# Moving the first span's weight splits from GpSimd to VectorE, with five staging buffers, a later norm and earlier down splits

### What is the reference?

```python
# attention: 4 batches x 8 heads, 576 positions, head_dim 64
scores = where(causal, -1e9, q @ k.T / 8 + cum[:, None] - cum[None, :])   # cum = cumsum(log f)
x = (softmax(scores) @ v)                      # -> (2304, 512)
# first layer, d_ff 1536
xn = x / sqrt(mean(x * x, -1) + 1e-6) * rms_g
x = (silu(xn @ w_gate) * (xn @ w_val)) @ w_out
# second layer, d_ff 2048
out = silu(x @ w_in) @ w_out2                  # all float32
```

### What was edited?

Raw splits, sums splits and the low parts of the next span's B blocks go from GpSimd to VectorE. Staging has five buffers (two in `stage_u`, three in `scratch`), and a list says which unit is split in which cycle or in the down-projection of the first half. The norm of the second span is taken in cycle 3 (it was in cycle 2), with its Newton steps in cycle 4 and the normalising in cycle 5; that of the third span in cycle 8, later in the cycle. GpSimd's squares for the second span are spread over cycles 0 and 1 and the first down-projection. The first two down pieces of every half are rounded by ScalarE and split by GpSimd early in the last cycle, as soon as the first product of the half is made. The outputs of the plain cycles use four rows of `scratch` in turn.

```diff
+STAGES1 = 5
+RAW_IN_CYCLE = {0: (2, 3), 1: (4, 5), 2: (6, 7), 4: (10, 11)}
+SUMS_IN_CYCLE = {0: (0, 1), 1: (2, 3), 2: (4, 5), 3: (8,), 4: (9,), 5: (10, 11)}
+RAW_IN_DOWN, SUMS_IN_DOWN = (8, 9), (6, 7)
+MEAN_CYCLE = {1: 3, 2: 8}
...
         def stage_of(q):
-            if q < UNITS1 and q % 3 == 2:
-                return scratch[:, 0:4, :].rearrange("p a t -> p (a t)")[:, 0:SUMS]
-            return stage_u[:, q % 3 if q < UNITS1 else q % 2, :]
+            if q < UNITS1 and q % STAGES1 >= 2:
+                at = (q % STAGES1 - 2) * SUMS
+                return scratch[:, 0:8, :].rearrange("p a t -> p (a t)")[:, at:at + SUMS]
+            return stage_u[:, q % STAGES1 if q < UNITS1 else q % 2, :]
+        def plain_output(u, i):
+            return scratch[:, 8 + 2 * u + PLAIN_ORDER.index(i) % 2, :]
...
# SyncE, load_unit
-                    wait(sp, sums_split, q - 2)
+                    wait(sp, sums_split, q - STAGES1 + 1)
...
+            def keep_and_load(q):
+                if q + STAGES1 < UNITS1:
+                    load_unit(q + STAGES1)
+                keep_sums(q)
...
# GpSimd, for each half g
                 for k, n in enumerate(CYCLES_OF[g]):
-                    if plain(n):
-                        if n + 1 < PLAIN:
-                            w_raw(2 * n + 2)
-                        w_sums(2 * n)
-                        if n + 1 < PLAIN:
-                            w_raw(2 * n + 3)
-                        w_sums(2 * n + 1)
-                    if norm_next and k < 2:
-                        for c in (0, 1) if k == 0 else (2, 3):
-                            square_sums(span_of(g) + 1, c, slice(0, SPAN))
-                    job(("cycle", n))
                     if n == CYCLES_OF[g][-1]:
                         w_down(PIECE_OF[g])
                         w_down(PIECE_OF[g] + 1)
+                    if n < 2:
+                        square_sums(1, n, slice(0, SPAN))
+                    if g == 2 and k < 2:
+                        for c in (0, 1) if k == 0 else (2, 3):
+                            square_sums(2, c, slice(0, SPAN))
+                    job(("cycle", n))
-                if g % 2 == 1 and g + 1 < NHALF:
-                    x = (g + 1) // 2
-                    xb_lo(x, "B11")
-                    xb_lo(x, "B21")
-                    w_down(PIECE_OF[g] + 2)
-                    xb_lo(x, "B22")
-                    w_down(PIECE_OF[g] + 3)
...
# ScalarE, w_down
                 if c < 2:
-                    act.wait_ge(multiplied, made_before(CYCLES_OF[g][-1]) + 4)
+                    act.wait_ge(multiplied, made_before(CYCLES_OF[g][0]) + 1)
...
# ScalarE, the other cycles
                     m1_copy(n, 1)
+                    if last:
+                        w_down(g, 0)
+                        w_down(g, 1)
...
-                        if last and i in (2, 3):
-                            w_down(g, i - 2)
...
# VectorE
+            def w_raw(q):
+                dve.wait_ge(raw_hi, q + 1)
+                nc.vector.tensor_tensor(raw_place(q, 1), stage_of(q), f32(raw_place(q, 0)), ALU.subtract).then_inc(raw_split, 1)
+            def w_sums(q):
+                dve.wait_ge(sums_hi, q + 1)
+                nc.vector.tensor_tensor(ws[:, 1, :], stage_of(q), f32(ws[:, 0, :]), ALU.subtract).then_inc(sums_split, 1)
...
+            def plain_cycle(n):
+                raws, sums = RAW_IN_CYCLE.get(n, ()), SUMS_IN_CYCLE[n]
+                if n == MEAN_CYCLE[1]:
+                    split_squares(1)
+                for q in raws[0:1]:
+                    w_raw(q)
+                s_sums(sums[0])
+                for q in raws[1:]:
+                    w_raw(q)
                 gate(n, 0)
+                if n != MEAN_CYCLE[1]:
+                    w_sums(sums[0])
                 hid_lo(n, 0, 1)
+                for q in sums[1:]:
+                    s_sums(q)
                 gate(n, 2)
...
+                for q in sums[1:]:
+                    w_sums(q)
                 gate(n, 3)
...
# VectorE, down-projection at the end of a span
-                        for name in ("T1", "T3", "T2", "T4"):
-                            t_sum(x, name)
-                        for name in T_ORDER:
-                            t_lo(x, name)
+                        t_sum(x, "T1")
+                        t_sum(x, "T3")
+                        t_sum(x, "T2")
+                        xb_lo(x, "B11")
+                        t_sum(x, "T4")
+                        xb_lo(x, "B21")
+                        t_lo(x, "T2")
+                        xb_lo(x, "B22")
+                        t_lo(x, "T3")
+                        t_lo(x, "T1")
+                        t_lo(x, "T4")
```

More of the change, by code:

```diff
@@ L118 @@
 UNITS1, UNITS2 = 2 * PLAIN, NF2 // 2
+STAGES1 = 5
[3 more added lines that the diff above has]
+MEAN_CYCLE = {1: 3, 2: 8}
 JOB_SLOTS = [("down", 1)] + [slot for g in range(2, HALVES1) for slot in [("cycle", n) for n in CYCLES_OF[g] if n != PLAIN + 2] + [("down", g)]]
 JOB = {slot: (UNITS1 + j // 2, ("raw", "sums")[j % 2]) for j, slot in enumerate(JOB_SLOTS)}
+BEFORE_MEAN, AFTER_MEAN = JOB["cycle", PLAIN + 1], JOB["down", 2]
 SQUARES_PAIR, SUMS_PAIR, MEAN_PAIR = 5, 10, 11
@@ L164 @@
         for _m in [OUTPUTS[i] for i in PLAIN_ORDER] if plain(_n) else M_ORDER:
-            if _m in ("M7", "C12") and _g < HALVES1 - 2 and _g % 2 == 0 and _n == CYCLES_OF[_g][-1]:
+            if _n in MEAN_CYCLE.values() and _m in ("M4", "C12"):
                 TURNS[_g] += [(_n, "mean", 0), (_n, "mean", 1)]
@@ L318, in build @@
         xt_split = sem("xt_split")
-        unit_in = [sem(f"unit_in{b}") for b in range(3)]
+        unit_in = [sem(f"unit_in{b}") for b in range(STAGES1)]
         raw_hi = sem("raw_hi")
@@ L378, in norm_tmp @@
                 return early_tmp[:, i, :]
-            return (late_sum, late_square)[i][:, :] if i < 2 else scratch[:, 8:10, :].rearrange("p a t -> p (a t)")
+            if i < 2:
+                return (late_sum, late_square)[i][:, :]
+            return scratch[:, 0:2, :].rearrange("p a t -> p (a t)") if span == 1 else scratch[:, 8:10, :].rearrange("p a t -> p (a t)")
         def norm_split(span, part):
@@ L489, in load_unit @@
                     src, a, b = w1, 6 * (q // 2) + q % 2, 6 * (q // 2) + 3 + q % 2
-                    buffer, count = q % 3, q // 3 + 1
-                    wait(sp, sums_split, q - 2)
+                    buffer = q % STAGES1
+                    wait(sp, sums_split, q - STAGES1 + 1)
                     if q == 2:
+                        sp.wait_ge(qk_split, NPAIRS)
+                    elif 2 < q < STAGES1:
                         sp.wait_ge(multiplied, 1)
@@ L495, in load_unit @@
                     src, a, b = w2, 4 * (q - UNITS1), 4 * (q - UNITS1) + 2
-                    buffer, count = q % 2, UNITS1 // 3 + (q - UNITS1) // 2 + 1
+                    buffer = q % 2
                     sp.wait_ge(sums_split, UNITS1 if q < UNITS1 + 2 else q - 1)
@@ L579, in _, with job @@
                     load_cum(p + 2)
[L580 to L584, removed]
-                    if plain(n):
-                        if n + 1 < PLAIN:
-                            keep_raw(2 * n + 2)
-                        keep_sums(2 * n)
-                        if n + 1 < PLAIN:
[L590 to L612, removed]
+            for q in range(2, STAGES1):
+                load_unit(q)
+            def keep_and_load(q):
+                if q + STAGES1 < UNITS1:
+                    load_unit(q + STAGES1)
+                keep_sums(q)
+            def job(slot):
+                if slot in JOB:
+                    q, part = JOB[slot]
                     if part == "raw":
@@ L618, in _ @@
                             load_unit(q + 1)
+            for g in range(NHALF):
+                load_down(g, 0)
+                load_down(g, 1)
+                for n in CYCLES_OF[g]:
+                    for q in RAW_IN_CYCLE.get(n, ()):
+                        keep_raw(q)
+                    for q in SUMS_IN_CYCLE.get(n, ()):
+                        keep_and_load(q)
+                    if n + 1 < NCYC and n + 1 >= PLAIN and n != CYCLES_OF[g][-1]:
+                        load_up(n + 1)
+                    job(("cycle", n))
+                if g == 1:
+                    load_unit(UNITS1)
+                if CYCLES_OF[g][-1] + 1 < NCYC and CYCLES_OF[g][-1] + 1 >= PLAIN:
+                    load_up(CYCLES_OF[g][-1] + 1)
+                load_down(g, 2)
+                load_down(g, 3)
+                if g == 0:
+                    for q in RAW_IN_DOWN:
+                        keep_raw(q)
+                    load_down(g, 4)
+                    keep_and_load(SUMS_IN_DOWN[0])
+                    load_down(g, 5)
+                    keep_and_load(SUMS_IN_DOWN[1])
+                else:
+                    for c in range(4, CHUNKS_OF[g]):
+                        load_down(g, c)
+                job(("down", g))
                 if g >= HALVES1 and g % 2 == 1:
@@ L784, in _ @@
```

(147 more changed lines are left out.)

43 lines of the change are left out of this document (26 added, 17 removed).

### What does the profiler show before the change?

How to read it: one execution, slowest core, us unless ns; L and a number is a source line. 1 busy time by engine, 2 the same in 40 slices (tenths; PEclk the granted TensorE clock), 3 DMA queues, 4 the chain that set the end, 5 groups by cost and what they waited for, 6 DMA issues and landing times.

```text
span 1127.4 us, 16293 instructions
## 1 busy us (share of the span) xinstructions
PE 1012.4 (90%) x5904; PEld 915.5 (81%) x5904; DVE 675.1 (60%) x1221; ACT 451.8 (40%) x970; POOL 398.1 (35%) x283
## 2 busy tenths in 40 slices
PE   6999998866696779999899898999979999899998
PEld 4777766766596779899799898998968889698887
DVE  5777768466364638868868168670583607654261
ACT  4777676322432322443423134252441525333251
POOL 2546633455333545323732424503051120502112
PEclk9999999986898889999899899999999999999999
DMA  7575551344434448665565665632624544263402
GB/s 227 155 230 167 162 154 56 122 168 149 137 106 168 153 174 307 234 225 215 196 240 199 243 260 203 255 149 72 251 61 168 196 158 160 56 242 133 167 28 85
DMA packets 58590, 192.57 MB, mean 171 GB/s; under 512 B 8272, under 2 KB 19024, under 8 KB 52368
## 3 DMA queue, kind: packets, MB, share of 16 engines
q1 hardware_dynamic: 58512, 191.54, 48.2%
HBM read 150.02 MB, written 41.49 MB: 170 GB/s over the span
## 4 chain that ended last, share of the span: by engine, by line
PE 63%; DMA 8%; POOL 8%; DVE 7%; issue 6%; ACT 5%; SPq 2%; DVEq 0%; ACTq 0%; POOLq 0%
PE banks L1528 11%; PE banks L1530 11%; PE banks L1529 11%; PE banks L1659 5%; PE banks L1660 5%; PE banks L1661 5%; PE banks L1442 4%; PE banks L1474 4%; DMA stage_d<-w 4%; PE banks L1413 3%; POOL ws L684 3%; DMA stage_u<-w 2%; POOL wd L709 2%; DVE scratch L1150 1%; PE banks L1416 1%
## 5 line engine op out<-in xcount | busy, mean ns | idle before, releaser
L1528 PE MATMUL banks<-xb,wu 128*128 128x384 f32 x864 | 293.7, 340 | 26.0 <-POOL wu L679 23.5
L1529 PE MATMUL banks<-xb,wu 128*128 128x384 f32 x864 | 292.2, 338 | 0.0
L1530 PE MATMUL banks<-xb,wu 128*128 128x384 f32 x864 | 292.0, 338 | 0.0
L709 POOL TENSOR_TENSOR wd<-stage_d,wd 128x512 fp32r<-128x512 f32 x84 | 117.9, 1407 | 388.7 <-ACT wd L890 388.7
L1528 PEld LDWEIGHTS banks<-xb,wu 128*128 128x128 f32 x864 | 165.1, 191 | 28.3 <-POOL wu L679 24.9
L1529 PEld LDWEIGHTS banks<-xb,wu 128*128 128x128 f32 x864 | 165.2, 191 | 0.2
L1530 PEld LDWEIGHTS banks<-xb,wu 128*128 128x128 f32 x864 | 164.9, 191 | 0.0
L1304 DVE TENSOR_TENSOR hid_main<-scratch,hid_main 128x384 fp32r<-128x384 f32 x144 | 114.0, 806 | 80.7 <-ACT hid_main L954 76.3
L1528 PE MATMUL banks<-hid_main,wd 128*128 128x384 f32 x288 | 102.8, 357 | 40.7 <-POOL wd L709 40.7
L945 ACT ACTIVATE scratch<-scratch 128x384 f32<-128x384 f32 x144 | 75.3, 523 | 127.1 <-DVE scratch L1255 61.7
L890 ACT ACTIVATE wd<-stage_d 128x512 fp32r<-128x512 f32 x84 | 52.5, 625 | 181.0 <-PE banks L1661 97.9
(11 more groups left out here) (162 smaller groups left out, 1794.9 us busy)
## 6 DMA issues: line engine op xcount, KB each, us to landing
wu<-kept SPq DMA_DIRECT2D x48, 1792.0 KB, 9.9
stage_d<-w SPq DMA_DIRECT2D x84, 256.0 KB, 2.7
kept<-ws SPq DMA_DIRECT2D x20, 1024.0 KB, 5.3
qk_raw<-qk_t SPq DMA_DIRECT2D x16, 576.0 KB, 3.5
cum_b<-cum_dram SPq DMA_DIRECT2D x32, 288.0 KB, 5.6
kept<-wu SPq DMA_DIRECT2D x12, 768.0 KB, 3.7
kept<-ws SPq DMA_DIRECT2D x8, 768.0 KB, 4.3
v_sb<-v_p SPq DMA_DIRECT2D x16, 320.0 KB, 4.5
```

Source lines behind the costliest of these rows:

```text
L709: nc.gpsimd.tensor_tensor(wd[:, d % 2, 1, :], stage_d[:, d % 2, :], f32(wd[:, d % 2, 0, :]), ALU.subtract).then_inc(wd_split, 1)
L1528: nc.tensor.matmul(dst, w_hi_part, m_hi, start=start, stop=False)
L1529: nc.tensor.matmul(dst, w_hi_part, m_lo, start=False, stop=False)
L1530: return nc.tensor.matmul(dst, w_lo_part, m_hi, start=False, stop=stop)
```

### What were the times without the change?

| | |
|---|---|
| time, median of 3 | 1129.46 us (1128.92 to 1130.7) |
| profiled execution | 1129.19 us, span 1127.4 us |
| busy over the span | TensorE 1012.4 us (90%), VectorE 675.1 (60%), ScalarE 451.8 (40%), GpSimd 398.1 (35%) |
| 190 to 230 us | TensorE 34.15 us busy of 40, clock 0.96 |
| 230 to 260, 260 to 290, 290 to 320 us | TensorE busy 19.77, 16.43, 24.99 us of 30 each; clock 0.78, 0.78, 0.86; GpSimd 16.21, 14.29, 10.87 |
| 320 to 350, 350 to 380, 380 to 410 us | TensorE busy 30.00, 19.53, 17.82 us; clock 1.00, 0.77, 0.85 |
| 410 to 440 us | TensorE 30.00 us busy of 30 (172 matmuls), clock 0.98 |
| GpSimd low part of a weight unit (L679, 1024 columns; L684, sums) | 2375 ns and 2583 ns, means over the span |
| a 128x384 matmul at full clock | 175 in 30.00 us (320 to 350 us), 0.171 us each |
| 600 to 1000 us, each 100 us | TensorE busy 90.96, 95.96, 92.33, 94.05 us |

### What happened to the run time?

Run time went down by 5.6%.

The kernel took 1066.62 us (median of four runs, 1065.55 to 1068.21) against 1130.08 us for the kernel before in the same measurement: a ratio of 0.944, with a 95% interval of 0.942 to 0.946. It is faster, by 63.5 us.

What follows compares the result with a forecast made beforehand. The first span was taken as bound by a chain of load, ScalarE rounding and GpSimd splits, not by TensorE. 1129.5 - 42 - 17 = 1070, put at 1074 us for VectorE's crowding; range 1054 to 1098.

Steps and rivals of the forecast that it cites:

- 37 us of waits: First span: of TensorE's waits for raw-weight splits (23.5 us), down-piece splits (24.1) and the norm's squares (8.9), some 37 us come back.
- 5 of slow clock: First span: 5 us come back from TensorE's slow clock, 0.77 to 0.86 in five of six stretches from 230 to 410 us.
- 17 of later waits: After 440 us: half of TensorE's 36 us of waits for down splits, mostly at a down-projection's start, goes: 17 us.
- a crowded VectorE: VectorE inherits GpSimd's splits; its crowding raises the forecast from 1070 to 1074 us.
- named the chain: First span: each unit is loaded, rounded on ScalarE and split on GpSimd, twice, before its staging buffer is loaded again.
- the third down piece of the second half: First span: it still loads behind the big weight reload, which keeps a few microseconds of wait.
- 16 us at best and 24 at worst: Plain cycles: VectorE's work per cycle, against 16.4 us of TensorE.
- cycles of 17 to 20 us: Plain cycles of the first span: expected length, against 16.4 us of TensorE's matmuls.
- 1.2 to 2.1: VectorE's 1024-wide splits: 2.1 us beside a busy GpSimd, perhaps 1.2 beside an idle one.
- the rival: VectorE, at 24 us per plain cycle, becomes a longer chain than GpSimd and delays gates: about 1140 us; slower 0.04.
- the third piece load earlier: Down-projections after 440 us: splitting two pieces early lets the third load earlier; later pieces can still be late.
- a burden on VectorE: The remainders of the next span's blocks, also given to VectorE, add to its work in the slower case.

### Why was the prediction right, and where it missed?

The forecast was 1074 us with a range of 1054 to 1098; the kernel took 1066.6. The forecast added up 37 us of waits and 5 of slow clock in the first span and 17 of later waits, and gave back about 4 for a crowded VectorE. The runs showed 33.5, 13.6 (over the whole kernel) and 16.7; VectorE's crowding is the 5.0 us of waits for gates, which the 33.5 already allow for.

**The main cause.** The largest part of the gain is the end of a closed chain: with three staging buffers each unit's load waited for an earlier unit's last split, and GpSimd's list put the split of the newly loaded unit ahead of the next one that would free a buffer. Load, issue, ScalarE and two GpSimd splits together took 27.9 us for two units where TensorE had 16.4 us of matmuls. Five buffers alone, put into the kernel before with every split still on GpSimd and in the old order, brought 36.9 of the 63.5 us and removed all 23.5 us of waits for raw weights. VectorE's splits alone brought 22.3 us and left 10.8 us of those waits; with the whole change in place but these splits on GpSimd the kernel took 1077.45 us against 1066.62, so there they were worth 10.8 us. The prediction named the chain but gave the change of engine and the depth together and did not say which was the larger.

**The waits of the first span: nearly right.** The prediction counted 37 of 56.5 us back; the waits fell to 20.8, so 35.7 came back. Of these 2.2 us lie after 440 us and stand in its later waits as well, so the first span itself gave 33.5. It said that the third down piece of the second half would stay late behind the weight reload: it did, and that wait is 9.9 us, the longest left, where the prediction had said a few microseconds.

**The clock: mis-sized.** The prediction counted 5 us for it, in the first span alone, and had no term for the later halves. Over the same matmuls, TensorE's busy time fell from 352.4 to 345.3 us up to the end of the first span, from 284.7 to 282.5 in the rest of the first layer and from 375.3 to 371.0 in the second: 7.1, 2.3 and 4.3 us. A wait can be followed by a slow stretch, which goes with it. The chain of the kernel after shows one behind the 9.9 us wait (340 to 385 us; L1613 to L1615 are the three passes of a product):

```profile
366.81 0.69 PE banks L1613
367.50 0.32 PE banks L1614
...
370.38 0.32 PE banks L1614
370.70 0.18 PE banks L1615
...
372.12 0.17 PE banks L1614
```

After the wait TensorE takes 0.32 us a matmul, its lower level of 1.2 GHz, and returns to 0.17 us at 370.7 us. The prediction had 8.6 us too few here, more than the 7.4 us by which its forecast was too high. The Trainium skill puts the two levels at 1.2 and 2.4 GHz and ties them to how busy the engine has been (TensorE: Matmul & The Clock Gate, "The HAM clock gate"); the 0.32 and 0.17 us agree, about 1 to 2. The price is not steady: VectorE's splits alone, in the kernel before, took 20.1 us of waits away and the busy time was 1013.8 us, not below 1012.4. And the second layer, with the same 18.6 us of waits, was busy for 375.3, 376.9 and 378.2 us in the kernel before, in that one and in the one with five buffers alone. So single parts of the 13.6 us are known to some 3 us only.

**VectorE as the new limit: over-sized.** The prediction had a plain cycle ask VectorE for 16 us at best and 24 at worst, took contention with GpSimd for the upper end, and expected cycles of 17 to 20 us. In the last five of the six plain cycles VectorE was busy for 7.9 to 14.0 us, and they took 16.6 to 17.4 us, TensorE's own pace. With GpSimd's splits gone most of the contention went too: the 1024-wide splits took 1.22 to 1.26 us, where 1.2 to 2.1 had been expected, and the hidden remainders fell from 1.27 to 0.66 us. With these splits put back on GpSimd and nothing else changed the hidden remainders took 1.18 us again, while the gates, which read one input from TensorE's banks, stayed at 0.55. The Trainium skill gives a formula for a fp32 tensor_tensor, (N + 151) / 0.96 ns (VectorE: DVE Perf Modes, "The TRN2 errata"); an estimate from it for 1024 columns is 1224 ns, and the trace agrees with 1222 for the raw splits. The Trainium skill also says that GpSimd's SBUF interfaces are shared with VectorE, with contention for VectorE instructions that have two SBUF inputs (GPSIMD Engine Reference, "Specifications"); the trace agrees, with 1175 against 658 ns for the remainders and 551 against 552 for the gates. VectorE made TensorE wait only 5.0 us, for gates. So the rival, a longer chain on VectorE and about 1140 us, showed up in these 5.0 us and no further.

**The later halves: right in size by luck, wrong in place and in part of the cause.** The prediction took half of 36 us, 17, as the gain of splitting two down pieces early. The waits fell by 16.7 us, from 37.5 to 20.8. That is luck: it expected half of the waits to go, and in the second layer all 18.6 us went while in the first layer they grew by 2.6, from 17.5 to 20.1. It also expected the early split to let the third piece load earlier. In the first layer's later spans the early split did not help: with the pieces split early TensorE waits 20.1 us in three waits, and with them split late again it waits 18.4 us in eight, because the third piece lands 12 to 13 us after its issue, behind 3.6 MB of weights. With that piece loaded first the kernel took 1050.18 us. In the second layer all 18.6 us of waits went, and the early split is only part of that: with it undone alone 9.9 us returned there (11.0 us of time in all), and with the B blocks' remainders back on GpSimd 5.6 us returned (5.5 us of time). The prediction had no term for the blocks as a gain; it named them only as a burden on VectorE. The other 3.1 us returned in neither run.

**What stays open.** The parts taken one by one (36.9 us for the buffers, 10.8 for VectorE's splits, 11.0 for the early down splits and 5.5 for the blocks) add up to 64.2 us against 63.5. But the first was added to the kernel before and the others were taken from the kernel after, so the sum doesn't show that nothing else counts. With five buffers alone the norm still cost 12.9 us of waits, and those are gone. The norm's place and the staggered order of splits were not run alone, and neither was the kernel before with three buffers and another order of splits, which might open the chain as well. The runs come from three measurements, in which the kernel before took 1130.08, 1129.51 and 1131.64 us, so a difference between two changed kernels can be off by 1 or 2 us.

### What carries over to other kernels?

Read the chain around a wait as a loop and ask which link closes it: where a buffer's reload hangs on the last reader of the buffer before, depth opens the loop, while a faster engine in it only shortens it (36.9 us against 22.3 here). When a split or a load is moved ahead, look at what stands before the next piece in the same queue: the wait goes to that one, as it went from the first down pieces to the third and then to the fourth. A TensorE wait can cost more than its own length, by the slow stretch behind it: here 13.6 us of busy time went with 50.0 us of waits, though with VectorE's splits alone 20.1 us of waits went and no busy time.

### What was not expected of the hardware?

VectorE did half as many operations again between 200 and 400 us (174 for 121) in 8.1 us more busy time, as its operations got shorter once GpSimd worked less beside it (87.38 us of GpSimd before, 47.11 after). With only the weight splits back on GpSimd (95.92 us there) VectorE needed the same 119 us for 136 operations. In the kernel with five buffers and GpSimd's splits one 256-wide sum on VectorE, in `scratch`, had a median of 2.52 us; in the kernel after the same sum had a median of 0.42 us, with 1.95 for the longest.
